# Dense-stage attention in 64-token halves, with lambda spread by a matrix product

**Trace summary.** One profiled execution on the slowest core, in us unless ns is written; L12 is line 12 of the kernel. 1 busy time (PEld: TensorE's weight loads), 2 busy tenths in 40 slices (PEclk: granted clock), 3 DMA queues, 4 the chain that ended last, 5 costly groups with the idle time before them and its releaser, 6 DMA issues.

```text
span 477.7 us, 8784 instructions
## 1 busy us (share of the span) xinstructions
PE 469.6 (98%) x3104; PEld 392.2 (82%) x3105; DVE 193.4 (40%) x420; ACT 168.0 (35%) x288; POOL 207.1 (43%) x214
## 2 busy tenths in 40 slices
PE   7999999999999999999999999999999999999996
PEld 5877878887877888887788888889999899999964
DVE  3753333333354622222463256666731355131212
ACT  1343334233254344443543456642111343111110
POOL 4894565544425445655444566623112325030102
PEclk9999999999999999999999999999999999999999
DMA  7884543432012170000570000122116977711101
GB/s 297 289 286 145 176 162 115 153 105 50 1 27 63 59 292 0 0 0 1 132 310 1 0 0 1 44 80 55 28 62 202 305 260 261 268 54 34 44 2 45
DMA packets 31325, 52.66 MB, mean 110 GB/s; under 512 B 8976, under 2 KB 19344, under 8 KB 31297
## 3 DMA queue, kind: packets, MB, share of 16 engines
q1 hardware_dynamic: 25952, 45.24, 28.8%
q0 software_dynamic: 2624, 7.03, 4.3%
q10 hardware_dynamic: 2720, 0.02, 0.3%
HBM read 45.88 MB, written 6.60 MB: 110 GB/s over the span
## 4 chain that ended last, share of the span: by engine, by line
PE 96%; DVE 1%; DMA 1%; issue 1%; ACT 0%; POOL 0%; SPq 0%; POOLq 0%; ACTq 0%
PE psum L1534 10%; PE psum L1542 9%; PE psum L1536 9%; PE psum L1535 9%; PE psum L1544 9%; PE psum L1543 9%; PE psum L1611 5%; PE psum L1613 5%; PE psum L1612 5%; PE psum L1627 5%; PE psum L1629 5%; PE psum L1628 5%; PE psum L1438 3%; PE psum L1472 2%; PE psum L1746 1%; PE psum L1463 1%
## 5 line engine op out<-in xcount | busy, mean ns | idle before, releaser
L648 POOL TENSOR_TENSOR wi_lo<-wd_raw,wi_hi 128x512 fp32r<-128x512 f32 x48 | 62.6, 1304 | 127.6 <-ACT wi_hi L827 126.9
L1534 PE MATMUL psum<-xT,wi_lo 128*128 128x512 f32 x192 | 76.6, 399 | 0.0
L1542 PE MATMUL psum<-act_lo,wo_hi 128*128 128x512 f32 x192 | 75.5, 393 | 0.2 <-DVE act_lo L1098 0.2
L1536 PE MATMUL psum<-xT,wi_hi 128*128 128x512 f32 x192 | 74.9, 390 | 0.0
L1544 PE MATMUL psum<-act_hi,wo_hi 128*128 128x512 f32 x192 | 74.8, 389 | 0.0
L1535 PE MATMUL psum<-xT,wi_hi 128*128 128x512 f32 x192 | 74.8, 389 | 0.0
L1543 PE MATMUL psum<-act_hi,wo_lo 128*128 128x512 f32 x192 | 74.8, 389 | 0.0
L1095 DVE SCALAR_TENSOR_TENSOR act_f<-psum,act_f 128x512 f32<-128x512 f32 x48 | 33.1, 689 | 87.3 <-ACT act_f L848 87.0
L653 POOL TENSOR_TENSOR wo_lo<-wd_raw,wo_hi 128x512 fp32r<-128x512 f32 x48 | 61.9, 1289 | 4.1 <-ACT wo_hi L832 4.1
L848 ACT ACTIVATE act_f<-psum 128x512 f32<-128x512 f32 x48 | 28.6, 597 | 90.1 <-PE psum L1536 90.1
L1611 PE MATMUL psum<-xe_lo,we_hi 128*128 128x256 f32 x192 | 54.5, 284 | 0.0
(11 more groups left out here) (216 smaller groups left out, 740.2 us busy)
## 6 DMA issues: line engine op xcount, KB each, us to landing
we_raw<-w_exp SPq DMA_DIRECT2D x40, 512.0 KB, 5.0
qk_in<-attn_qk SPq DMA_DIRECT2D x10, 512.0 KB, 4.5
kv_in<-attn_kv SPq DMA_DIRECT2D x10, 512.0 KB, 4.0
wd_raw<-w_dense SPq DMA_DIRECT2D x16, 256.0 KB, 3.3
x_d<-x_r SPq DMA_DIRECT2D x12, 256.0 KB, 3.7
wd_raw<-w_dense SPq DMA_DIRECT2D x16, 128.0 KB, 3.0
wd_raw<-w_dense SPq DMA_DIRECT2D x32, 64.0 KB, 2.7
qk_more<-attn_qk SPq DMA_DIRECT2D x2, 512.0 KB, 5.1
```

What stands on the lines that cost most here:

```text
L648: nc.gpsimd.tensor_tensor(wi_lo[:, r, :], dense_raw(f, 0), wi_hi[:, r, :].bitcast(F32), ALU.subtract).then_inc(s_wil, 1)
L1534: nc.tensor.matmul(h, w_lo, hi, start=(c == 0), stop=False)
L1536: mm = nc.tensor.matmul(h, w_hi, hi, start=False, stop=(c == DC - 1))
L1542: nc.tensor.matmul(bank(ACC + c), hi, act_lo[:, r, :], start=first, stop=False)
```

**Starting point.**

| what | value |
|---|---|
| time, median of 3 | 479.05 us (478.84 to 481.32) |
| profiled execution, its own time | 479.49 us |
| its span | 477.7 us |
| TensorE matmul busy | 469.6 us, 98% |
| TensorE weight load busy | 392.2 us, 82% |
| VectorE, ScalarE, GpSimd busy | 193.4, 168.0, 207.1 us |
| chain that ended last | TensorE 96%, VectorE 1%, DMA 1% |
| DMA share at 0-15 and 15-30 us | 0.85, 0.85 |
| waits of TensorE in the first 150 us | 1.4 us for ones, 1.1 us for the first qk_in, 0.4 us for a state |

**Reference program.**

```python
block = 64
Dmask = np.where(rel >= 0, lam[:, None, None] ** rel[None, :, :], 0.0)
lam_pow = lam[:, None, None] ** (pos[None, :, None] + 1)
for b in range(nb):
    intra = np.einsum('bhic,bhjc->bhij', qb, kb) * Dmask[None]
    intra = np.einsum('bhij,bhjd->bhid', intra, vb)
    inter = np.einsum('bhid,bhde->bhie', qb * lam_pow[None], kv_state)
    out[:, :, sl] = intra + inter
    kb_dec = kb * rev_pow[None]
    kv_state = lam_block[None, :, None, None] * kv_state + np.einsum('bhsd,bhse->bhde', kb_dec, vb)
...
h = x @ w_in
g = np.maximum(0.01 * h, h)
return (g @ w_out).astype(np.float32)
...
h = np.maximum(x[mask] @ w1[e], 0.0)
out[mask] = gate_w[mask, None] * (h @ w2[e])
```

**Change tried.** In the dense stage each chunk is worked as two halves of 64 tokens: scores only inside a half, two updates, a middle state, and products of 64 rows, 64 stationary columns and 64 moving columns, laid so that four parts of the array take turns. The carried state is updated on VectorE straight from the products, so GpSimd's decayed state goes. The values come in two groups, the second behind the first block of the next layer. At the start, lambda is spread by a product with a row of ones, the query's decay is made by four scans, and the scores of chunk 0 are handed on by four heads in the program's order, with its values ahead of the scores of chunk 1. The warm-up products go from 7 and 1 to 3 and 5. Core of the diff:

```diff
-WARM = (7, 1)
+WARM = (3, 5)
...
-            sp.dma_start(lam_b[:], bass.AP(tensor=lam.tensor, offset=0, ap=[[0, P], [1, H]])).then_inc(s_in, 16)
+            act.dma_start(lam_1[:].rearrange("p a t -> p (a t)"), lam.rearrange("(o h) -> o h", o=1)).then_inc(s_lam, 16)
...
+            nc.vector.tensor_copy(lam_b[:], bank(0)[:, 0:H + PAIRS]).then_inc(s_lamb, 1)
...
+            def query_decay():
+                for a in range(PAIRS):
+                    nc.vector.tensor_tensor_scan(q_decay[:, a, :], lam_b[:, H + a:H + a + 1].broadcast_to([P, P]),
+                                                 impulse[:, P:P + 1].broadcast_to([P, P]), 1.0, ALU.mult, ALU.add).then_inc(s_tables, 1)
...
+            def half_scale(n, u, updated=True):
+                if updated:
+                    dve.wait_ge(s_up, n + 3)
+                dve.wait_ge(s_sc, 2 * n + 2)
+                dve.wait_ge(s_o, n + 1)
+                nc.vector.tensor_tensor(probs[:, u, :, 0:D].rearrange("p (a t) i -> p t a i", t=2),
+                                        psum[:, 6:8, 0:PAIRS * D].rearrange("p t (a i) -> p t a i", a=PAIRS),
+                                        half_mask[:].rearrange("p (a t) i -> p t a i", t=2), ALU.mult).then_inc(s_pr, 2)
+            def next_half(to, frm, s, ready):
+                for a in range(PAIRS):
+                    last = nc.vector.scalar_tensor_tensor(out=to[:, a, :], in0=frm[:, a, :], scalar=q_decay[:, a, D - 1:D],
+                                                          in1=half_update_of(s)[:, a * D:(a + 1) * D], op0=ALU.mult, op1=ALU.add)
+                last.then_inc(ready, 1)
...
+            def half_scores(n, u, loaded):
+                pe.wait_ge(s_qk[u], loaded)
+                pe.sem_inc(s_pass, 1)
+                for h in range(H):
+                    rows = slice((h % 2) * D, (h % 2 + 1) * D)
+                    for s in range(2):
+                        mm = nc.tensor.matmul(half_scores_of(h)[half_rows(s)], qk_of(u)[rows, 1, h // 2, half_rows(s)],
+                                              qk_of(u)[rows, 0, h // 2, s * D:(s + 1) * D], start=True, stop=True)
+                    if h >= H - 2:
+                        mm.then_inc(s_sc, 1)
+            def half_updates(n, u, loaded, scaled=False):
...
+                for h in range(H):
+                    for s in range(2):
+                        mm = nc.tensor.matmul(half_update_of(s)[(h % 2) * D:(h % 2 + 1) * D, (h // 2) * D:(h // 2 + 1) * D],
+                                              k_dec[half_rows(s), u, h, :], kv_of(u)[half_rows(s), 1, h * D:(h + 1) * D],
+                                              start=(h < 2), stop=True, skip_group_check=True)
+                mm.then_inc(s_up, 1)
+            def half_state_part(n, u, last=False):
...
+                for s in range(2):
+                    frm = state_mid if s else start_state(u)
+                    for i in range(2):
+                        for h in (2 * i, 4 + 2 * i, 5 + 2 * i, 1 + 2 * i):
+                            rows = slice((h % 2) * D, (h % 2 + 1) * D)
+                            nc.tensor.matmul(out_at(6, h)[:, s * D:(s + 1) * D], frm[rows, h // 2, :],
+                                             q_dec[rows, u, h // 2, s * D:(s + 1) * D], start=(s == 0 and i == 0), stop=False,
+                                             skip_group_check=True)
+            def half_values(n, u, turned):
+                if turned:
+                    pe.wait_ge(s_ho, n - (LEAD - 1))
+                    pe.sem_inc(s_pass, 1)
+                for i in range(2):
+                    for s, h in ((1, 2 * i + turned), (1, 4 + 2 * i + turned), (0, 5 + 2 * i - turned), (0, 1 + 2 * i - turned)):
+                        mm = nc.tensor.matmul(out_at(6, h)[:, s * D:(s + 1) * D], kv_of(u)[half_rows(s), 1, h * D:(h + 1) * D],
+                                              probs[half_rows(s), u, h, 0:D], start=False, stop=True, skip_group_check=True)
+                mm.then_inc(s_o if turned else s_ho, 1)
...
             pe.wait_ge(s_ones, 1)
             warm(WARM[0])
+            pe.wait_ge(s_one, 1)
+            pe.wait_ge(s_lam, 16)
+            nc.tensor.matmul(bank(0)[:, 0:H], one_row[:], lam_1[:].rearrange("p a t -> p (a t)"), start=True, stop=True,
+                             skip_group_check=True)
...
+            warm(WARM[1])
             scores(0, 0, 16, score_bank(0))
-            warm(WARM[1])
+            attend(0, 0, 0, 16, out_bank(0), first=True, shared=False)
             scores(1, 1, 16, score_bank(1))
-            for hp in range(PAIRS):
-                for side in range(2):
-                    mm = nc.tensor.matmul(bank(0)[side * D:(side + 1) * D, hp * P:(hp + 1) * P], last_row[:],
-                                          decay_mask[:, 2 * hp + side, 1:P + 1], start=(hp == 0), stop=True, skip_group_check=True)
-            mm.then_inc(s_qp, 1)
-            attend(0, 0, 0, 16, out_bank(0), first=True, shared=False)
...
-                        scores(c, u, 16 * m, 6)
-                    layer1(n + 1, 1, 0)
...
+                        half_scores(c, u, 16 * m)
+                        half_updates(c, u, 16 * m)
+                        layer1(n + 1, 1, 0)
                         layer2(n, 0)
-                        attend(c, u, u, 16 * m, 6, last=(last and u == 1))
+                    half_state_part(c, u, last=last and u == 1)
+                    half_values(c, u, False)
...
-                    layer1(n + 2, 0, 0)
+                    layer1(n + 2, 0, 0, between=(c, u, True))
                     layer2(n + 1, 1)
```

More of the change, by code:

```diff
@@ L282, in state_of, with half_rows, half_scores_of, half_update_of @@
                 return psum[:, score_bank(n):score_bank(n) + 2, 0:2 * D]
-            at = out_bank(n) + 1 if isinstance(n, int) else 7
+            at = out_bank(1 - n) + 1 if isinstance(n, int) and n < 2 else 7
             return psum[:, at, 2 * P:2 * P + PAIRS * D]
+        def half_rows(s):
+            return slice((1 - s) * D, (2 - s) * D)
+        def half_scores_of(h):
+            return psum[:, 6 + h % 2, (h // 2) * D:(h // 2 + 1) * D]
+        def half_update_of(s):
+            return psum[:, 7 - s, 2 * P:2 * P + PAIRS * D]
+        def start_state(u):
+            return state_odd if u else state
         def by_halves(x):
@@ L311, in fused_program @@
         s_mask = sem("decay_mask_of_head_made")
-        s_qp = sem("query_decay_spread")
+        s_lam = sem("lambda_loaded")
+        s_spread = sem("lambda_spread")
+        s_one = sem("row_of_ones_made")
+        s_lamb = sem("lambda_on_all_partitions")
         s_tables = sem("query_decay_ready")
-        s_row = sem("row_select_made")
         s_fill = sem("scratch_filled")
@@ L322, in fused_program @@
         s_sd = sem("state_decayed")
+        s_hm = sem("half_mask_made")
+        s_hk = sem("half_decay_made")
+        s_mid = sem("middle_state_ready")
+        s_ho = sem("attn_out_half_done")
         s_st = sem("state_ready")
@@ L455, in next_kv @@
             def next_kv(n, u, done):
-                sp.wait_ge(s_up, done + 3)
+                if isinstance(done, int) and done < LEAD:
+                    sp.wait_ge(s_up, done + 3)
+                else:
+                    sp.wait_ge(s_o, done + 3)
                 sp.sem_inc(s_pass, 1)
@@ L677, in scatter_early, with decays @@
                                             ).then_inc(s_out, 16)
[L679 to L685, removed]
+            def decays(n, m, u):
+                pool.wait_ge(s_kv[u], 16 * m)
+                pool.wait_ge(s_up, n + 1)
+                nc.gpsimd.tensor_tensor(k_dec[:, u], kv_of(u)[:, 0].rearrange("p (h d) -> p h d", h=H),
+                                        half_decay[:].unsqueeze(2).broadcast_to([P, H, D]), ALU.mult).then_inc(s_kd, 1)
+                pool.wait_ge(s_qk[u], 16 * m)
+                pool.wait_ge(s_o, n + 1)
+                nc.gpsimd.tensor_tensor(q_dec[:, u].rearrange("p a (s i) -> p a s i", s=2),
+                                        qk_of(u)[:, 0].rearrange("p a (s i) -> p a s i", s=2),
+                                        q_decay[:, :, 0:D].unsqueeze(2).broadcast_to([P, PAIRS, 2, D]), ALU.mult).then_inc(s_qd, 1)
             def step(i, f, r):
@@ L690, in step, with chunk_pair @@
                 split_out(i + 1, (f + 1) % FC1, 1 - r)
-            def chunk_pair(m, last=False):
+            def chunk_pair(m):
                 decays(m * 2, m, 0)
@@ L696, in chunk_pair @@
                 step(m * 4 - 7, m * 4 - 7, 1)
-                decays(m * 2 + 1, m, 1, last)
+                decays(m * 2 + 1, m, 1)
                 step(m * 4 - 6, m * 4 - 6, 0)
@@ L703, in _ @@
             split_out(0, 0, 0)
+            pool.wait_ge(s_hk, 2)
             chunk_pair(2)
-            with pool.Fori(3, 5) as m:
+            with pool.Fori(3, 6) as m:
                 chunk_pair(m)
-            chunk_pair(5, last=True)
             pool.wait_ge(s_fill, 16)
```

(114 more changed lines are left out.)

43 lines of the change are left out of this document (22 added, 21 removed).

**After the run.** New time over old: 0.9875, so faster.

The changed kernel takes 473.40 us (median of 4, 472.66 to 473.61) against 478.94 us of the kernel before beside it. The ratio is 0.9875, 95% interval 0.9852 to 0.9897: about 1.2% faster, 5.5 us. The profiled execution took 473.61 us, its span is 471.9 us, against 477.7 us before.

What follows compares the result with a forecast made beforehand. TensorE was taken to set the time, so its hold by attention counted. From 479.05 us, 1.0 us came off for eight chunks and 1.3 us for the start: 476.7, say 476.6 us, range 472.8 to 481.5.

Steps and rivals of the forecast that it cites:

- third visit: Dense stage, second group of the values: one more visit to TensorE per chunk, put at about 0.25 us.
- TensorE sets the time and waits for nobody in the dense stage: Whole kernel: TensorE is 96% of the chain that ended last, so the time attention holds it counts.
- The forecast for all eight chunks: Dense-stage attention: 3.05 us a chunk instead of 3.2 us, a gain of 1 us over eight chunks.
- the price of a small step: Dense-stage chunk: each of four steps of 32 instructions taken at 0.70 us, 2.8 us together; 0.60 us if ideal.
- 0.15 us left: Dense-stage chunk: gain forecast from 3.2 us before to 3.05 us after, third visit included.
- the way to 486 us: Dense-stage small products: about 30 ns an instruction at best, four steps 4.0 us a chunk, 8.4 us lost; slower 0.12.
- The start: Start of the kernel: 1.3 us off, with the dense stage beginning that much earlier.
- The product for the query's decay: Start of the kernel: this 1.10 us product goes from TensorE's line.
- The first load's earlier place in its queue: Start of the kernel: the first qk load leads its queue, counted within the 1.3 us gain.

**Why the prediction was right in direction and wrong in size.**

The main cause of the gain: the 64 x 64 products of the dense stage take turns between the four parts (quarters of 64 rows by 64 columns) of TensorE's array, and scores and values, now made only inside a half of 64 tokens, have half the columns to run in each part. So a chunk holds TensorE for 0.62 us less in the dense stage (period 13.90 us against 14.52 us). With only that part of the change the kernel took 474.97 us against 479.24 us, 4.3 us less, where the whole change brought 5.5 us. When the products of scores and updates took turns between two parts only, the period was 14.51 us again and the kernel took 477.61 us; with runs in one part 486.79 us.

| step of one chunk | columns in each part, before | after | time to the next product, before | after |
|---|---|---|---|---|
| scores | 1024 | 512 | 1.09 us | 0.51 us |
| update | 512 | 512 | 0.56 us | 0.58 us |
| state part | 512 | 512 | 0.60 us | 0.52 us |
| values | 1024 | 512 | 0.92 us | 0.34 + 0.39 us |
| sum | | | 3.17 us | 2.34 us |

The columns are worked out from the shapes and counts of the rows. The third visit adds 0.20 us in the dense products next to it (0.32 us for the last before it and 0.34 us for the first behind it, where 0.23 us is usual), so the table gives 3.17 - 2.34 - 0.20 = 0.63 us, against 0.62 us by the period. Nearly all of it comes from the scores and the values; the update gains nothing.

- That TensorE sets the time and waits for nobody in the dense stage held. It had no wait in the chunks there before or after, so work saved on it came through: 0.62 us in each of the six periods from chunk 5 to chunk 11 is 3.7 us, of the 3.9 us by which this stage got shorter in the traces. The forecast for all eight chunks was 1.0 us.
- The step that failed is the price of a small step: 0.70 us for each of the four, 2.8 us a chunk. Measured are 0.51, 0.58, 0.52 and 0.73 us, 2.34 us in all. That is 0.46 us a chunk, 3.7 us over eight chunks. The prediction had 0.60 us as the ideal, from the old state part, and took 0.70 us because no row showed whether instructions can follow each other every 19 ns. They did so every 16 ns: 32 in 0.51 us. The 0.60 us itself held a change to another shape of product: the same state products ahead of small ones of their own kind took 0.48 us.
- The third visit was put at 0.25 us. A fourth visit per chunk, tried by itself, brought the kernel to 475.79 us: 0.34 us a visit by the kernels' times, 0.39 us by the period. So the visit was put somewhat too low, which took back a little of the first error. The prediction had 0.15 us left as a difference between two sums of 3 us, and so the error in one term moved the gain fourfold.
- Doubling the number of instructions was feared as the way to 486 us. It costs nearly nothing: with the state part in half as many instructions of twice the columns (and the middle state's share left out) the kernel took 473.02 us and the period fell by only 0.03 us. What does bring such a loss is the order of the products: with runs in one part the kernel took 486.79 us. That this is near the feared 486 us is chance, since the cause is another.
- The start was forecast at 1.3 us. The traces show 1.2 us at the first dense product, and from 1.2 to 1.9 us over eight profiles with this start; by itself the new start brought 1.8 us (477.47 us). The number is near partly by luck, since its parts are others. The product for the query's decay was counted at its busy 1.10 us and held TensorE for 0.92 us. Not seen was that TensorE runs at about half pace until somewhere between 7 and 10 us, and that scores 1 would move out of that stretch (1.98 us before, 1.03 us after). Nor was the slow third state part, which took 0.9 us back. The first load's earlier place in its queue brought nothing here, since scores 0 start at 5.57 us in both kernels: now they stand behind the warm-up products, and with fewer of these they start without a wait at 5.15 us (4 instead of 5) or 4.30 us (2). With 4 the kernel took 472.8 us, 0.6 us less.
- The expert stage came out about 0.7 us shorter, by the two profiles. The change doesn't act there, and kernels with either part of it alone show the shorter time as well, so this looks like chance in the one profile of the kernel before; that isn't shown by a second one.

Open stays what made the 0.63 us gap in the third state part of the changed kernel's profile; the profile names only issue, and a second profile of the same kernel has it in another form.

**What to carry to other kernels.**

Count a small product on TensorE by the columns per part and by how many parts the program's neighbours keep at work, not by the number of instructions: the same 32 took 1.38 us in runs on one part and 0.51 us in turns over four. Splitting a masked product in halves pays only if the freed parts are filled by the order of issue. Charge each visit of small products between large ones (0.34 to 0.39 us here) by itself, and don't take a step's distance to a product of another shape for its distance to its own kind; where the forecast is a small difference of large sums, let the range say so.

**What the runs showed of the hardware.**

- f32 products of 64 x 64 x 64 in four parts by turns started one instruction every 16 ns on average (32 in 0.51 us), in one part every 43 ns (1.38 us), both at a granted clock of 1.00. With two parts in turn, scores and updates together took 1.67 us for 64 instructions, 26 ns each.
- A product that has to wait for its own engine's previous group showed 0.18 us of idle time, and 0.36 us more distance in all.
- A visit of 64 x 64 products between products of 128 x 128 x 512 cost 0.34 us by the kernels' times and 0.39 us by the period, apart from the products themselves.
- Early in the run products ran at about half their later pace, while the row of the granted clock reads 1.00: 16 instructions of the scores in 2.01 us at 5.57 us, 1.98 us at 8.12 us in the kernel before, and 1.03 us later. When it ends differs: with 2 warm-up products behind lambda's product the values of chunk 0 took 0.99 us to the next product from 7.10 us on, and the same values took 1.22 us from 7.78 us on in the changed kernel and 1.70 us from 7.79 us on in the kernel with the same start and the old dense stage. The DMA queues alone don't explain it: their share is 1.00 from 18.60 to 20.00 us as well, where the values take their usual 0.92 us. The clock row doesn't show the slow stretch; the distances do.
